# Strassen-Winograd MLP groups summed in place in PSUM, with the next x's differences and low halves on GpSimd

**Profiler page.** One profiled execution on the slowest core, in us unless ns is written; L12 is line 12 of the kernel. 1 busy time (PEld: TensorE's weight loads), 2 busy tenths in 40 slices (PEclk: granted clock), 3 DMA queues, 4 the chain that ended last, 5 costly groups with the idle time before them and its releaser, 6 DMA issues.

```text
span 1282.3 us, 15417 instructions
## 1 busy us (share of the span) xinstructions
PE 1172.4 (91%) x5018; PEld 943.0 (74%) x5018; DVE 891.8 (70%) x1305; ACT 639.3 (50%) x1081; POOL 564.3 (44%) x483
## 2 busy tenths in 40 slices
PE   9998779988889998889998888999888999899899
PEld 8876558866668886767886676888676788677798
DVE  6885977866567776576786666777657677755666
ACT  8754535555454455453455545445545344554322
POOL 4654748434444433443443443443344444245310
PEclk9998989998999998998999899999899999999999
DMA  9678795621226431224552122643122443222462
GB/s 375 207 243 264 268 239 193 188 99 66 99 68 178 149 132 66 90 74 105 171 152 99 65 99 72 174 148 132 66 89 76 117 159 131 99 99 82 100 170 89
DMA packets 142271, 176.12 MB, mean 137 GB/s; under 512 B 92400, under 2 KB 113008, under 8 KB 129392
## 3 DMA queue, kind: packets, MB, share of 16 engines
q0 software_dynamic: 17280, 115.35, 26.9%
q1 hardware_dynamic: 124480, 59.27, 16.6%
q10 hardware_dynamic: 432, 0.52, 0.1%
HBM read 147.98 MB, written 27.13 MB: 137 GB/s over the span
## 4 chain that ended last, share of the span: by engine, by line
PE 59%; DVE 16%; POOL 7%; issue 7%; DMA 5%; ACT 3%; SPq 2%; DVEq 0%; ACTq 0%; POOLq 0%
PE ring L2022 28%; PE y_acc L2004 12%; PE out_acc L2004 8%; DMA combined<-wg 4%; DVE h_lo L1702 3%; PE ring L2110 3%; POOL w_in L899 2%; PE y_acc L1935 2%; POOL h_lo L884 2%; DVE x_ops L1619 2%; DVE ring L1882 2%; PE ring L2038 1%; DVE ring L1718 1%; ACT act L1137 1%; DVE w_in L1713 1%
## 5 line engine op out<-in xcount | busy, mean ns | idle before, releaser
L2022 PE MATMUL ring<-x_ops,stream 128*128 128x512 f32 x1260 | 311.1, 393 | 11.7 <-DVE x_ops L1619 6.7
L899 POOL TENSOR_TENSOR w_in<-w_in 128x512 f32<-128x512 f32 x100 | 157.2, 1572 | 360.5 <-DVE w_in L1713 360.5
L2022 PE MATMUL ring<-y_ops,stream 128*128 128x512 f32 x840 | 232.9, 414 | 72.7 <-DVE h_lo L1702 61.3
L2022 PEld LDWEIGHTS ring<-x_ops,stream 128*128 128x128 f32 x1260 | 237.1, 189 | 65.7 <-issue 8.5
L2022 PEld LDWEIGHTS ring<-y_ops,stream 128*128 128x128 f32 x840 | 157.3, 195 | 134.8 <-DVE h_lo L1702 85.4
L1137 ACT ACTIVATE act<-w_in 128x512 f32<-128x512 f32 x140 | 88.5, 632 | 260.7 <-POOL h_lo L884 155.0
L2004 PE MATMUL y_acc<-h_hi,wd 128*128 128x512 f32 x560 | 206.5, 423 | 0.0
L2004 PE MATMUL out_acc<-h_hi,wd 128*128 128x512 f32 x560 | 188.8, 389 | 0.4 <-DVE h_lo L1702 0.4
L1702 DVE TENSOR_TENSOR h_lo<-act,h_hi 128x512 fp32r<-128x512 f32 x160 | 143.0, 894 | 47.8 <-ACT h_hi L1151 47.6
L2004 PEld LDWEIGHTS y_acc<-h_hi,wd 128*128 128x128 f32 x560 | 116.7, 208 | 30.8 <-DVE h_lo L1702 3.8
L1861 DVE TENSOR_TENSOR ring<-ring,act 128x512 f32<-128x512 f32 x40 | 28.0, 700 | 149.8 <-ACT act L1137 149.8
(11 more groups left out here) (288 smaller groups left out, 1923.6 us busy)
## 6 DMA issues: line engine op xcount, KB each, us to landing
stream<-combined POOLq DMA_DIRECT2D x100, 1024.0 KB, 5.1
combined<-wg SPq DMA_DIRECT2D x28, 512.0 KB, 5.9
stream<-combined POOLq DMA_DIRECT2D x20, 512.0 KB, 4.2
qk_in<-in_k_dram SPq DMA_DIRECT2D x9, 512.0 KB, 8.9
qk_in<-in_q_dram SPq DMA_DIRECT2D x9, 512.0 KB, 9.9
v_in<-in_v_dram SPq DMA_DIRECT2D x72, 64.0 KB, 2.4
combined<-wu SPq DMA_DIRECT2D x8, 512.0 KB, 5.2
w_in<-in_moe_w_out_dram SPq DMA_DIRECT2D x12, 256.0 KB, 3.9
```

The costliest lines, as they stand in the source:

```text
L899: nc.gpsimd.tensor_tensor(c22, u_sum[i % 2], t_sum, ALU.add).then_inc(c22_ready, 1)
L2022: ins = nc.tensor.matmul(part_bank(i, part), streamed(group_base(p) + i, s, w_part, at), made[:, 0 if x_part else 1, OPERAND[part], :], st ...
```

**Old kernel.**

| | before |
|---|---|
| time, median of 3 (lowest to highest) | 1285.56 us (1283.05 to 1286.39) |
| profiled execution: time, span | 1283.98 us, 1282.3 us |
| PE, DVE, ACT, POOL busy | 1172.4, 891.8, 639.3, 564.3 us |
| mean granted TensorE clock | 0.963 |
| PE before a product, waiting for h_lo of L1702 | 62.8 us in 44 waits |
| PE before a product, waiting for y_ops of L1753 | 10.9 us in 15 waits |
| chain that ended last | PE 59%, DVE 16%, POOL 7%, issue 7%, DMA 5%, ACT 3% |

**Computes.**

```python
qn = q / (norm(q, axis=1) + 1e-06)            # q, k, v: 1 x 6016 x 256
kn = k / (norm(k, axis=1) + 1e-06)
s = kn.transpose(0, 2, 1) @ qn / tau          # 256 x 256
a = exp(s - s.max(-1)); a /= a.sum(-1) + 1e-09
x = v @ a                                     # 6016 x 256
xn = x / sqrt(mean(x * x) + 1e-06) * rms_g
g = xn @ w_gate                               # 256 x 1536
y = (g * sigmoid(g) * (xn @ w_val)) @ w_out   # back to 256
h = y @ w_in2                                 # 256 x 2048
out = (h - tanh(h)) @ w_out2                  # back to 256
```

**Change tried.** P1, P6, P7 and P4 now add up in one PSUM bank, and P5 and P3 in another; ACT copies P1, P5 and P1+P6 (u) out between them, and DVE makes c11, c12 and c22 by one addition each; c21 is the bank itself. POOL adds nothing in the groups any more: the second gate, the c22 sum, two of the four tanh subtractions and the fourth block's low half go to DVE. TensorE's half blocks of the down-projection are interleaved between the products. POOL makes the four differences of the next x and the low halves of its seven operands, which DVE made. Five, not eight, of the ten sets of combined weights are made in the first tile, and the other five by POOL in the first pair. At the turn from gated to wide groups, products of group 13 go between those of group 12. The diff, cut to its core:

```diff
-PART_ORDER = (P1, P6, P5, P7, P2, P4, P3)
-TURN_ORDER = (P1, P5, P6, P7, P2, P3, P4)
+PART_ORDER = (P1, P5, P2, P6, P3, P7, P4)
+WIDE_ORDER = (0, 1, 3, 2)
...
-    EARLY_SETS = 8
+    EARLY_SETS = 5
...
         def part_bank(i, part):
-            n = {P1: i % 2, P2: i % 2, P6: 1 - i % 2, P5: 2, P3: 2, P7: 3, P4: 3}[part]
-            return ring[:, n, :]
+            return ring[:, {P5: 2, P3: 2, P2: 3}.get(part, i % 2), :]
...
-            def gate_second(p, f):
-                slot = act[:, gated_slot(f, 1), :]
-                pool.wait_ge(curve_ready[1], unit_count(p, f, 1))
-                pool.wait_ge(c22_ready, unit_count(p, f, 1))
-                nc.gpsimd.tensor_tensor(slot, c22, slot, ALU.mult).then_inc(unit_made[1], 1)
...
-            def both_sums(p, i):
-                n = group_base(p) + i + 1
-                pool.wait_ge(sum_u, n)
-                pool.wait_ge(sum_t, n)
-                if i == G:
-                    pool.wait_ge(unit_made[1], n - 1)
-                elif n > 1:
-                    pool.wait_ge(*(curve_ready[3], wide_count(p, i - G - 1)) if i > G else
-                                 (curve_ready[3], wide_count(p - 1, WIDE_GROUPS - 1)) if i == 0 else
-                                 (unit_made[1], n - 1))
-                    if i == 0 or i > G:
-                        pool.wait_ge(unit_made[3], wide_base(p) + max(i - G, 0))
-                nc.gpsimd.tensor_tensor(c22, u_sum[i % 2], t_sum, ALU.add).then_inc(c22_ready, 1)
+            load_group(1, 2)
+
...
+            def difference(q, n, into, a, b):
+                pool.wait_ge(xs_ready, 4 * q + 4)
+                if n > 1:
+                    pool.wait_ge(x_diff, 4 * q + n - 1 if n == 2 else 4 * q + n)
+                nc.gpsimd.tensor_tensor(into, a, b, ALU.subtract).then_inc(x_diff, 1)
+
+            def low_operand(q, x):
+                pool.wait_ge(xop_hi, PARTS * q + X_ORDER.index(x) + 1)
+                nc.gpsimd.tensor_tensor(x_ops[:, 1, x, :], x_raw(x), f32(x_ops[:, 0, x, :]),
+                                        ALU.subtract).then_inc(xop_lo, 1)
+
+            def next_x(p, g):
+                if g == 5:
+                    difference(p, 0, x_t1, xt2[:, 0, :], xt[:, 0, :])
+                    difference(p, 1, x_t3, xt2[:, 1, :], xt2[:, 0, :])
+                    difference(p, 2, x_t2, xt2[:, 1, :], x_t1)
+                    difference(p, 3, x_t4, xt[:, 1, :], x_t2)
+                if g == 6:
+                    low_operand(p, B11)
+                    low_operand(p, B21)
+                    low_operand(p, T1)
+                    low_operand(p, T2)
+                if g == 7:
+                    low_operand(p, T3)
+                    low_operand(p, B22)

             def pair(p):
                 for i in range(GROUPS):
-                    if 0 < i < G:
-                        gate_second(p, i - 1)
-                    both_sums(p, i)
-                    load_group(*(p, i + 2) if i + 2 < GROUPS else (p + 1, i + 2 - GROUPS))
+                    if p > 1 or i > 0:
+                        load_group(*(p, i + 2) if i + 2 < GROUPS else (p + 1, i + 2 - GROUPS))
                     if i == 0 and p > 1:
-                        low_last(p - 1, WIDE_GROUPS - 1)
-                    if p == 1 and 0 < i <= 2 * (SETS - EARLY_SETS):
...
-                        if g > 0:
-                            low_last(p, g - 1)
...
-                        pool.wait_ge(curve_ready[1], unit_count(p, i, 1))
-                        nc.gpsimd.tensor_tensor(act[:, 1, :], c12, act[:, 1, :], ALU.subtract).then_inc(unit_made[1], 1)

             for p in range(1, PAIRS + 1):
                 pair(p)
-            low_last(PAIRS, WIDE_GROUPS - 1)
...
+            def copy_u(p, i):
+                n = group_base(p) + i
+                if n >= 1:
+                    act_e.wait_ge(c12_ready, n)
+                act_e.wait_ge(product_done, products(p, i, P6))
+                nc.scalar.copy(u_copy, part_bank(i, P6)).then_inc(u_copied, 1)
...
+            def wide_group(p, i):
+                g = i - G
+                if g == 0:
+                    turn(p)
+                    copy_p1(p, i + 1)
+                else:
+                    if g > 1:
+                        copy_p1(p, i)
+                    cast_block(p, i - 1, 2)
+                    copy_p5(p, i)
+                    (next_x(p, g) if p < PAIRS else last_x(g))
+                    copy_u(p, i)
...
+                curve_of(p, i, 0, ACT.Tanh)
+                curve_of(p, i, 1, ACT.Tanh)
+                cast_block(p, i, 0)
+                curve_of(p, i, 3, ACT.Tanh)
+                cast_block(p, i, 1)
+                curve_of(p, i, 2, ACT.Tanh)
+                cast_block(p, i, 3)
...
+            def make_c11(p, i):
+                n = group_base(p) + i
+                if n > 0:
+                    dve.wait_ge(*(unit_made[0], n) if i == 0 or i > G else (curve_ready[0], n))
+                dve.wait_ge(p1_copied, n + 1)
+                dve.wait_ge(product_done, products(p, i, P2))
+                nc.vector.tensor_tensor(c11, p1_copy, part_bank(i, P2), ALU.add).then_inc(c11_ready, 1)
...
+            def make_c22(p, i):
+                n = group_base(p) + i
+                if n > 0:
                     if 0 < i <= G:
-                        dve.wait_ge(curve_ready[1], unit_count(p, i - 1, 1))
+                        dve.wait_ge(unit_made[1], n)
                     else:
-                        dve.wait_ge(unit_made[1], n)
-                dve.wait_ge(product_done, products(p, i, P3))
-                nc.vector.tensor_tensor(c12, u_sum[i % 2], part_bank(i, P3), ALU.add).then_inc(c12_ready, 1)
+                        dve.wait_ge(unit_made[3], wide_base(p) + max(i - G, 0))
+                dve.wait_ge(p5_copied, n + 1)
+                dve.wait_ge(product_done, products(p, i, P7))
+                nc.vector.tensor_tensor(c22, p5_copy, part_bank(i, P7), ALU.add).then_inc(c22_ready, 1)
...
+            def gate_times_value(p, i, k):
+                slot = block_at(i, k)
+                dve.wait_ge(curve_ready[k], unit_count(p, i, k))
+                if k == 0:
+                    dve.wait_ge(product_done, products(p, i, P4))
+                else:
+                    dve.wait_ge(c22_ready, group_base(p) + i + 1)
+                nc.vector.tensor_tensor(slot, (part_bank(i, P4), c22)[k], slot, ALU.mult).then_inc(unit_made[k], 1)
+
+            def less_curve(p, i, k):
+                slot = block_at(i, k)
+                n = group_base(p) + i + 1
+                dve.wait_ge(curve_ready[k], unit_count(p, i, k))
+                if k != 2:
+                    dve.wait_ge({0: c11_ready, 1: c12_ready, 3: c22_ready}[k], n)
+                nc.vector.tensor_tensor(slot, sum_of(i, k), slot, ALU.subtract).then_inc(unit_made[k], 1)
...
+            def gated_group(p, i):
...
+                else:
+                    gate_times_value(p, i - 1, 0)
+                    low_block(p, i - 1, 1)
+                    if i == 1 and p > 1:
+                        turn_pair_out(p - 1, 0)
+                    make_c11(p, i)
+                    low_block(p, i - 1, 0)
+                if i == V_AT[0]:
+                    turn_v(2 * p + 1, TILE if p < PAIRS else SHORT)
+                if i == V_AT[1] and p < PAIRS:
+                    turn_v(2 * p + 2, TILE)
+                if i == V_LOW_AT[0]:
+                    split_pair_v(2 * p + 1, TILE if p < PAIRS else SHORT)
+                if i == V_LOW_AT[1] and p < PAIRS:
+                    split_pair_v(2 * p + 2, TILE)
+                make_c12(p, i)
+                make_c22(p, i)
+                gate_times_value(p, i, 1)
+                if i == 0 and p > 1:
+                    turn_pair_out(p - 1, 1)
...
+            def wide_group(p, i):
+                g = i - G
+                if g == 0:
+                    turn(p)
+                else:
+                    low_block(p, i - 1, 3)
+                    (next_x_first(p, g) if p < PAIRS else last_x(g))
+                    low_block(p, i - 1, 2)
+                    make_c11(p, i)
+                    if p < PAIRS:
+                        next_x_second(p, g)
+                make_c12(p, i)
+                less_curve(p, i, 0)
+                make_c22(p, i)
+                less_curve(p, i, 1)
+                low_block(p, i, 0)
+                less_curve(p, i, 3)
+                low_block(p, i, 1)
+                less_curve(p, i, 2)
...
+                def part_1(i):
+                    if i == G:
+                        pe.wait_ge(px_copied, 4 * p + 2)
+                    elif i == G + 1 and p < PAIRS:
+                        pe.wait_ge(px_copied, 4 * p + 4)
+                    elif 2 <= i <= G + 1:
+                        pe.wait_ge(unit_made[0], group_base(p) + i - 1)
+                    elif i >= G + 2 or p > 1:
+                        pe.wait_ge(unit_made[2], wide_base(p) + (i - G - 1 if i > G else i - 1))
```

(172 more changed lines are left out.)

473 lines of the change are left out of this document (163 added, 310 removed).

**Effect.** New time over old: 0.8991, so faster.

The kernel takes 1155.51 us (median of 4, 1153.12 to 1157.99) where the one before took 1285.67 us (median of 4): a ratio of 0.8991, 95% interval 0.8967 to 0.9015. The profiled execution has a span of 1154.8 us.

What follows compares the result with a forecast made beforehand. It took TensorE to bound the gated groups and a chain through engines, including POOL, to bound the wide ones. Wide groups, turn and added costs gave 1285.6 - 63 - 15 + 5 = 1213 us, range 1180 to 1248.

Steps and rivals of the forecast that it cites:

- the chain: Wide groups: products, DVE sums, POOL sum of 1.62 us, curve, POOL subtraction, low half, bank free again; claimed to hold the group.
- banks free earlier: Wide groups: four products sharing a bank would free each bank earlier; no separate size given.
- 63 us forecast: Wide groups: saving of 1.8 us in each of 7 groups over 5 pairs, 63 us.
- The floor of 10.2 us: Wide groups: TensorE's 45 matmuls at 0.227 us each need 10.2 us per group.
- The fear that DVE with eleven operations and the next x would be near its limit: Wide groups: DVE needs 7.5 us, the next x adds up to 3 us, so a few groups come near DVE's limit.
- The 13.0 us taken for before: Wide groups before the change: the same product recurs 13.04 us apart, taken as the group's length.
- the 11.2 us: Wide groups after the change: estimated length of one group, 11.2 us.
- 0.93 in a wide stretch: Wide groups before: the stretch was granted only 0.93 of the clock, where the dense gated one had 1.00.
- 5 us more forecast: Gated groups: three copies and a c22 wait between products, plus five weight sets on POOL in the first pair, cost 5 us.
- The step that failed: Gated groups: TensorE has no gap, 40.00 us busy of 40; 33 matmuls, 7.5 us per group, work and limit unchanged.
- 15 us forecast: Turn from gated to wide groups: interleaving group 13 saves perhaps 3 us a pair, 15 us.
- contention from this part in groups 17 to 19: Wide groups 17 to 19: ten POOL operations would slow DVE's operations by contention; no separate size given.

**Why the prediction was wrong.**

**The main cause.** The kernel went from 1285.67 to 1155.51 us, a ratio of 0.8991, mainly because TensorE hardly waits inside the wide groups any more (idle 13.9 us of 93 in seven of them before, 3.2 us of 76 after), and for that the new order of products, banks and half blocks counts for about twice what taking GpSimd out of the loop counts for. In the wide groups 13 to 19 of one pair, 315 matmuls took 93 us before; 87 us with GpSimd's arithmetic moved to DVE in the old order; 81 us in the new order with most of that arithmetic still on GpSimd; and 76 us with both. On the whole kernel the new order with that arithmetic on GpSimd took 1174.33 us, GpSimd's arithmetic moved away in the old order 1240.74 us. Before, a bank held a block until its low half was made, and products waited 62.8 us in all for low halves; with GpSimd's arithmetic moved away they still waited 47.5 us; in the new order no product waits for one. The new banks pay little without the interleaving: with the down-projections put back as whole blocks the kernel took 1265.58 us, with 109.8 us of waits in 100 groups for the sum c22 that must be read before the next product adds onto its bank. Whether the interleaving would pay with the old banks is open.

**The direction was right, and so was the mechanism in the main.** The prediction said faster, with GpSimd's sum and subtraction out of the chain, banks free earlier, and the gated groups still bound by TensorE. It gave 1213 us and 1180 to 1248; the time lies 25 us below that range. It named GpSimd's exit and the banks and gave neither a share; the runs give the larger one to the new order, since moving GpSimd's arithmetic alone gave 1240.74 us, a third of the gain. The forecast was 73 us less, and the span fell by 127.5 us: 22.3 us more in the wide groups, 18.9 us in the gated groups and 14.9 us in the first tile, and 1.6 us less in the turns.

**The wide groups were mis-sized: 63 us forecast, 85.3 us measured.** The 35 groups went from 466.0 us (13.3 each) to 380.8 us (10.9 each), where 13.0 and 11.2 were taken. The floor of 10.2 us fits: TensorE was busy 72.8 us in seven groups, 10.4 us each. The fear that DVE with eleven operations and the next x would be near its limit in several groups was too great: it was busy 65.7 of 76 us, and the groups are 0.7 us over the floor on average. The 13.0 us taken for before also held low clock (0.94 over these seven groups), for which the 11.2 us had no term.

**The clock was read and then left out of the sum.** The prediction noted 0.93 in a wide stretch and gave it no term. Over the span, 1282.3 us times (1 - 0.963) is 47 us of lost clock before, and 1154.8 times (1 - 0.999) is 1 us after. By this estimate, which is high where TensorE also idled at the low clock, about 46 of the 127.5 us between the two spans is clock that came back; PE's busy time fell by 55.4 us for the same 5018 matmuls. Reckoned in the same way by stage, some 30 us were lost in the wide groups, 8 in the first tile, 7 in the gated groups and 2 in the turns. They are part of the stages' differences and do not come on top of them. The page "TensorE: Matmul & The Clock Gate" of the Trainium skill, section "A second HAM failure mode: psum-queue depth-cycling", tells of a kernel whose frequent short idles between groups of matmuls made the clock go back and forth between its two levels. The trace of before agrees with it (waits of up to 2.6 us before products, stretches at 1.2 GHz, mean 0.963). The run with whole blocks does not: waits in 100 groups, about 1.1 us each, and a clock of 0.997.

**The gated groups: 5 us more forecast, 13.9 us less measured.** The step that failed said that in the gated groups TensorE has no gap and that nothing changes there; it took one window in the middle of a pair for the whole stage. Pair 3's gated groups took 99.2 us before and 92.5 us after, which is 408 matmuls at 0.227 us. The 6.7 us were at their start; the first 20 us before, with the busy time of PE, PEld, DVE, ACT and POOL, then the granted clock, DMA share and GB/s:

```profile
585.00:605.00 20.00, 17.34 (x64) 13.37 (x63) 12.78 (x20) 7.42 (x14) 5.96 (x5) 0.83 0.48 108
```

Part was waits (2.0 us for a low half of x, 0.6 us for an h_lo) and part low clock (0.83, so 3.4 us). Over the five pairs the waits for low halves of x made by DVE were 6.7 us, and none is left; with this work on DVE again in the new order they did not come back, so its place on GpSimd is not what removed them. The copies and c22 fit between products, since half blocks stand between them. Pair 1 alone is longer, 96.3 for 92.0 us: with only two sets of weights to make there, it took 92.3 us, and with five sets but the second gate left on GpSimd 91.2 us, so it takes both the five sets beside it and the gate on DVE. That was the 5 us feared (4.3 us), and the other four pairs gave back 18.2 us.

**The first tile was missing from the sum: 14.9 us.** Making eight sets of weights there again, with the old order of transfers, brought 14.1 us back (and 4.0 us off the first pair), for a total of 1165.35 us; the number of sets and the order of transfers were not told apart. About 8 of the 14.9 us is clock: the stage had 0.95 before and 1.00 after. The block split that also moved has no part in it: put back alone, the kernel took 1155.16 us.

**The turn: right.** 15 us forecast, 13.4 us measured. No run put the turn back alone.

**The next x on GpSimd brings nothing.** With the differences and low halves on DVE again the kernel took 1152.66 us, a ratio of 0.8965 (0.8951 to 0.8978) for 0.8991 (0.8967 to 0.9015). The prediction counted contention from this part in groups 17 to 19. That was right, and small: DVE's low halves take 777 ns on average with it and 742 ns without, and the wide groups of pairs 1 to 4 are 0.7 to 0.8 us longer with it.

**What to carry to other kernels.**

Where products add up in one bank and a sum must be read between them, put independent matmuls of at least the reader's length between the dependent ones: here one block of 1.36 us hid a sum of 0.69 us and its way, and without it each group lost 1.1 us. Reckon the low-clock time of a stretch as a term of its own (its length times one less the granted clock), and look at the whole stage, not one clean window of it. Moving elementwise work to GpSimd to unload DVE can be worth nothing where DVE still has room: here 30 us of work moved took only 9.2 us off DVE, since the rest got slower.

**What the runs showed of the hardware that was not expected.**

Waits alone do not tell the clock. With 109.8 us of waits in 100 places of about 1.1 us the granted clock was 0.997; before, with 62.8 us in 44 places of up to 2.6 us for one operand and others beside, it was 0.963; with GpSimd's arithmetic on DVE in the old order 0.982. The length, the number and the place of the waits all differ between these kernels; what in the pattern decides was not tried.

A DVE subtraction with both inputs in SBUF took 3.17 us while GpSimd ran two of its own, as if it had stood still for both. The timeline of the kernel after, in a wide group:

```profile
689.74 3.17 DVE L1703 TENSOR_TENSOR h_lo<-act,h_hi 128x512 fp32r<-128x512 f32 x1
689.80 2.54 POOL L895 TENSOR_TENSOR x_ops<-xt,x_ops 128x512 fp32r<-128x512 f32 x2
```

Most of its kind take 0.68 us (the median of the 280); 0.68 and 2.54 make 3.22. The same pairing stands in pairs 1 to 4, 3.16 or 3.17 us each time. The page "SBUF — State Buffer" of the Trainium skill, section "Who interferes with whom", says that a DVE instruction with two SBUF inputs contends with a GpSimd instruction that reads SBUF, and calls such contention an exclusive lock; these rows agree. It also says that the order of issue decides who blocks: by the profile's start times the DVE operation came 0.06 us before GpSimd's first and was still the one held, for two in a row.
